# Twelve weight subtractions change engine, and the order of the first loads changes

## The diff under test

The subtraction for the low half moves from GpSimd's program to VectorE's, for all pieces. In the first four items ScalarE and VectorE take pieces 0 to 3 after stages 3, 8, 14 and 20 of that list (before 3, 7, 11 and 15). In the queue an item's load goes in between the pieces 2 and 3, 3 and 4, 4 and 5.

```diff
@@ SyncE
             load_item(3)
             load_weight(0, 2)
+            load_item(4)
             load_weight(0, 3)
-            load_item(4)
+            load_item(5)
             load_weight(0, 4)
-            load_item(5)
+            load_item(6)
             load_weight(0, 5)
-            for m in range(6, ITEMS):
+            for m in range(7, ITEMS):
                 load_item(m)
@@ GpSimd
-            def split_weight(r, g):
-                _, hi, lo, _ = wpiece(g)
-                po.wait_ge(s_whi, n_w(r, g))
-                engine.tensor_tensor(lo, wstage(g), hi.bitcast(F32), ALU.subtract).then_inc(s_wlo)
...
-            stages(attention_stages(0), {3: 0, 7: 1, 11: 2, 15: 3})
+            stages(attention_stages(0))
@@ ScalarE
-            stages(attention_stages(0), {3: 0, 7: 1, 11: 2, 15: 3})
+            stages(attention_stages(0), {3: 0, 8: 1, 14: 2, 20: 3})
@@ VectorE
+            def split_weight(r, g):
+                _, hi, lo, _ = wpiece(g)
+                ve.wait_ge(s_whi, n_w(r, g))
+                engine.tensor_tensor(lo, wstage(g), hi.bitcast(F32), ALU.subtract).then_inc(s_wlo)
...
+                    if s in extra:
+                        split_weight(0, extra[s])
...
-                    if b * NC + c + 2 < TILES:
-                        split_tile(r, b * NC + c + 2)
+                    t = b * NC + c
+                    if t + 2 < TILES:
+                        split_tile(r, t + 2)
+                    if t % 3 == 2 and t // 3 < 2 * KD:
+                        split_weight(r, 2 * KD + 2 + t // 3)
...
+                        if r == 0 and n == 0 and f in (1, 3):
+                            split_weight(0, 4 + f // 2)
+                        if n + 1 == HALVES and f in (2, 5):
+                            split_weight(r, 2 * KD + f // 3)
...
-            stages(attention_stages(0))
+            stages(attention_stages(0), {3: 0, 8: 1, 14: 2, 20: 3})
```

More of the change, by code:

```diff
@@ L368, in decay_queries, with stages @@
                                      fs[:, i, :].unsqueeze(1).broadcast_to([ROWS, 2, HT]), ALU.mult).then_inc(s_qd)
-            def stages(at, extra=()):
-                for s, what in enumerate(at):
+            def stages(at):
+                for what in at:
                     if what[0] == "score" and what[2] == 0 and what[1] + 2 < ITEMS:
                         decay_queries(what[1] + 2)
-                    if s in extra:
-                        split_weight(0, extra[s])
             def power(r, n):
@@ L388, in block1 @@
                             stages(PLAN.get(n * NF + f, ()))
-                        if r == 0 and n == 0 and f in (1, 3):
-                            split_weight(0, 4 + f // 2)
                         if n + 1 < HALVES and f == STATS_AT:
@@ L395, in block1 @@
                             engine.partition_all_reduce(worst_all[:, :], worst1[:, :], P, RMAX).then_inc(s_worst_all)
[L396 to L399, removed]
             for dst, value in ((least[:, :], DECAY_MIN), (half[:, :], -0.5), (worst[:, :], 0.0), (qs[:, :, :, :], 0.0)):
@@ L410, in _ @@
             with engine.If(bad != 0):
-                for g in range(2 * KD):
-                    split_weight(1, g)
                 block1(1)
@@ L610, in states, with stages @@
                 engine.tensor_tensor(state[:, p, g0:g0 + chunks, :], sums[:, 0:chunks, :], ends, ALU.mult).then_inc(s_state)
-            def stages(at):
-                for what in at:
+            def stages(at, extra=()):
+                for s, what in enumerate(at):
                     m = what[1]
@@ L806, in _ @@
             with engine.If(bad != 0):
+                for g in range(2 * KD):
+                    split_weight(1, g)
                 recurrent()
```

## The program it belongs to

```python
state = f[:, :, t, :, None] * state + einsum('bhd,bhe->bhde', k[:, :, t], v[:, :, t])   # gated linear attention,
y[:, :, t] = einsum('bhd,bhde->bhe', q[:, :, t], state)                                  # 4 batches, 8 heads, 768 steps
...
ch = np.maximum(xn @ w_ch1, 0.0) @ w_ch2        # block 1: layer norm, 384 -> 1536 -> 384, x + ch
...
h = np.maximum(xt @ w_tok1, 0.0) @ w_tok2       # token mixing, 768 -> 256 -> 768
u = x + h.transpose(0, 2, 1)
h2 = np.maximum(u @ w_ch1, 0.0) @ w_ch2         # block 2: 384 -> 1536 -> 384, u + h2
```

## The kernel as it stood

| what | value |
|---|---|
| time, median of 3 | 908.88 us |
| the profiled execution's own time / its span | 908.86 / 906.9 us |
| mean granted clock of TensorE | 0.973 |
| TensorE matmul busy | 845.8 us (93%) |
| VectorE busy | 431.1 us (48%) |
| ScalarE busy | 208.0 us (23%) |
| GpSimd busy | 123.5 us (14%) |

### Its profile

The page is one execution under the profiler, slowest core; times in us unless marked ns, Lnnn a source line. Parts: engine busy times, 40 slices in busy tenths (PEclk is TensorE's granted clock), DMA queues, the critical chain, the costliest instruction groups (busy, mean ns, idle before and its releaser), DMA issues.

```text
span 906.9 us, 13103 instructions
## 1 busy us (share of the span) xinstructions
PE 845.8 (93%) x5472; PEld 816.7 (90%) x5472; DVE 431.1 (48%) x858; ACT 208.0 (23%) x415; POOL 123.5 (14%) x63
## 2 busy tenths in 40 slices
PE   2659999999999999999999968999999999999997
PEld 2549899999999999999999967989999999999996
DVE  6866676664765747657332277522232222322221
ACT  2312222221222222222122253122112121211210
POOL 4523321110202112112001154000000000000000
PEclk9859999999999999999999988999999999999999
DMA  6350211111112121221000221000000000000000
GB/s 188 99 154 30 80 35 30 57 29 58 35 53 57 30 57 29 58 64 64 1 1 1 70 73 67 1 1 1 27 27 1 27 1 27 27 1 27 1 27 30
DMA packets 34259, 37.23 MB, mean 41 GB/s; under 512 B 15761, under 2 KB 33169, under 8 KB 34193
## 3 DMA queue, kind: packets, MB, share of 16 engines
q1 hardware_dynamic: 34192, 36.32, 13.2%
HBM read 31.59 MB, written 4.72 MB: 40 GB/s over the span
## 4 chain that ended last, share of the span: by engine, by line
PE 87%; DVE 4%; issue 2%; POOL 2%; DMA 2%; ACT 1%; SPq 1%; POOLq 0%
PE bank L934 12%; PE bank L919 11%; PE bank L921 11%; PE bank L920 11%; PE bank L936 11%; PE bank L935 11%; PE bank L839 4%; PE bank L861 4%; PE bank L867 3%; DVE xs_lo L699 2%; PE bank L907 2%; PE bank L876 1%; PE bank L850 1%; DMA fs<-in_f_t 1%; PE bank L979 1%
## 5 line engine op out<-in xcount | busy, mean ns | idle before, releaser
L680 DVE SCALAR_TENSOR_TENSOR hid_lo<-bank,hid_hi 128x384 fp32r<-128x384 f32 x192 | 107.0, 557 | 355.0 <-ACT hid_hi L482 355.0
L934 PE MATMUL bank<-w_hi,hid_hi 128*128 128x384 f32 x576 | 200.1, 347 | 0.0
L919 PE MATMUL bank<-act_hi,w_hi 128*128 128x384 f32 x576 | 197.5, 343 | 2.5 <-DVE act_lo L672 1.4
L482 ACT ACTIVATE hid_hi<-bank 128x384 fp32r<-128x384 f32 x192 | 94.4, 492 | 443.0 <-PE bank L921 443.0
L921 PE MATMUL bank<-act_hi,w_lo 128*128 128x384 f32 x576 | 193.9, 337 | 0.0
L920 PE MATMUL bank<-act_lo,w_hi 128*128 128x384 f32 x576 | 193.5, 336 | 0.0
L936 PE MATMUL bank<-w_hi,hid_lo 128*128 128x384 f32 x576 | 193.2, 335 | 0.0
L935 PE MATMUL bank<-w_lo,hid_hi 128*128 128x384 f32 x576 | 192.8, 335 | 0.0
L934 PEld LDWEIGHTS bank<-w_hi,hid_hi 128*128 128x128 f32 x576 | 108.3, 188 | 4.1 <-issue 3.7
L919 PEld LDWEIGHTS bank<-act_hi,w_hi 128*128 128x128 f32 x576 | 109.0, 189 | 3.2 <-DVE act_lo L672 1.7
L920 PEld LDWEIGHTS bank<-act_lo,w_hi 128*128 128x128 f32 x576 | 109.0, 189 | 0.0
(11 more groups left out here) (66 smaller groups left out, 727.7 us busy)
## 6 DMA issues: line engine op xcount, KB each, us to landing
fs<-in_f_t SPq DMA_DIRECT2D x32, 168.0 KB, 2.4
ks<-in_k_t SPq DMA_DIRECT2D x32, 168.0 KB, 2.5
qs<-in_q_t SPq DMA_DIRECT2D x64, 72.0 KB, 2.4
vs<-in_v_n SPq DMA_DIRECT2D x32, 144.0 KB, 2.5
stage<-in_w_ch SPq DMA_DIRECT2D x6, 768.0 KB, 4.8
stage<-in_m_ch SPq DMA_DIRECT2D x6, 768.0 KB, 4.4
out<-o_sb SPq DMA_DIRECT2D x24, 192.0 KB, 2.0
stage<-in_w_tok SPq DMA_DIRECT2D x2, 768.0 KB, 6.4
```

The source lines that it names most:

```text
L482: engine.activation(hid_hi[:, t % HID, :], src[:, 0:HT], ACT.Relu).then_inc(s_hid_hi)
L680: engine.scalar_tensor_tensor(hid_lo[:, t % HID, :], src, 0.0, hid_hi[:, t % HID, :].bitcast(F32), ALU.max, ALU.subtract).then_inc(s_hid)
L919: engine.matmul(pb[:, 0:HT], w1_hi[:, k, cols], hi, start=k == 0, stop=False)
L934: engine.matmul(dst, hid_hi[:, i, cols], w2_hi[:, f, :], start=f == 0, stop=False)
```

## On the chip

The kernel now needs 2.6% less time.

The changed kernel took 886.1 us (median of 4 runs, 885.16 to 888.1) against 909.16 us (4 runs of the kernel before on the same chip, 908.8 to 912.21): 23.1 us less, a ratio of 0.9742, 95% interval 0.9715 to 0.9769. The profiled execution took 888.1 us with a span of 886.2 us; it is the slowest of the four, 2.0 us above their median, so the two profiles show 20.7 us of the gain. It is fourteen subtractions that moved, and not twelve: twelve of block 1 and block 2 (`w_lo`) and two of the mixing (`t_lo`).

What follows compares the result with a forecast made beforehand. The kernel was taken as bound by TensorE except in two places, the first four items (start) and the mixing, and the change acts in both. The sum was 909 - 9 - 11 = 889 us, range 882 to 898 us.

Steps and rivals of the forecast that it cites:

- The rival: Idle-subtraction run: GpSimd's 3.45 us against VectorE's 1.75 us made low and staging halves late; 885 to 888 us, no chance given.
- The claim that VectorE stands still beside GpSimd's subtraction: First four items and mixing: state update 6.03 us beside two subtractions, 0.31 us without; three xs_lo 7.70 us.
- An estimated 1.7 us for one subtraction on VectorE: Each moved subtraction: about 1.7 us on VectorE, estimated by size from 0.55 us for 384 columns.
- Start, about 9 us: First four items: state updates return some 10 us, four subtractions add 6.8 us, waits go; block 1 starts 9 us sooner.
- a little over 2 us of piece handling: Start: time behind the 3.79 us wait, expected to go once items 4 and 5 come early enough.
- The four subtractions inside block 1 would cost nothing: Inside block 1: the four subtractions fit in VectorE's idle time.
- Mixing, 11 of 19 us lost: Mixing: 183 matmuls took 50 us where 31 us are needed, 19 us lost; 11 us taken as returning.
- The fear that pieces 10 and 11 would be waited for as loads: Mixing: these pieces may now be waited for as loads, one reason not all 19 us return; no separate size.
- The other side, 924 us: Whole kernel: VectorE's stalls are its own and stay, twelve 1.7 us subtractions added; chance 0.03 slower by over 0.2%.

## Review

### Why the prediction was right

The forecast was 889 us, from 909 - 9 (start) - 11 (mixing), with a range of 882 to 898 us; measured were 886.1 us. The gain was 23.1 us by the medians, where the forecast had 20.

**The main cause of the gain** is that GpSimd no longer holds up VectorE. In the rows shown here, an instruction of VectorE with two operands in SBUF that came while GpSimd ran its two-operand subtraction did not get through before that was done, however short it was. Before the change a state update of 0.3 us took 6.03 us beside two such subtractions, and three `xs_lo` (the low halves of three tiles, 1.49 us afterwards) took 7.70 us, three times over in the mixing. The number that shows it as a cause: idle subtractions on GpSimd, for which nothing waits, put into the changed kernel, brought it from about 886 us back to 905.3 us, and the mixing from 58.9 us to 70.6 us. Memsets in the same places, 3.3 us at a place where the idle subtraction takes 2.11 us, cost nothing (886.55 us).

The rival was that GpSimd takes twice as long and gives its results late. The idle work shows that the standing still is enough without it, as nobody took a result there. In the mixing this had no part: TensorE was idle for 12.3 us there before the change, 10.4 us of it behind xs_lo, and neither it nor VectorE or ScalarE ever waited for a weight half or a load. At the start it did have one: the load of item 4 stood in the queue behind a piece that waited for a subtraction, and that is what the new order of the loads took away.

The Trainium skill, SBUF — State Buffer, section "🔬 SBUF: two separate sides", describes this as an exclusive lock on a port pair shared by VectorE and GpSimd, which for a VectorE instruction with two SBUF inputs matters only against a GpSimd operation that reads SBUF. This case's runs agree on both points: 5.31 us for three xs_lo beside the subtractions, 1.49 us beside the memsets.

**The claim that VectorE stands still beside GpSimd's subtraction** held, as above. VectorE did 14 pieces more and its busy time fell, from 431.1 to 423.7 us.

**An estimated 1.7 us for one subtraction on VectorE**: 1.75 us measured, against 3.45 us (the median) on GpSimd. The 0.55 us for 384 columns, scaled by size alone, would have given 2.2 us; 1.7 us comes out when the 0.31 us for 144 columns is used as well, which makes 0.001 us for each column more. The Trainium skill, GPSIMD Engine Reference, section "3.1 Elementwise — side-by-side cycle accounting", has a ratio of 1.96 for an fp32 addition of two tensors with 2048 columns; the ratio here, at 1536 columns, is 3.45 / 1.75 = 1.97.

**Start, about 9 us**: 8.6 us measured at the first norm, but that the two are so close is in part luck. The load of item 2 came 2.6 us later in the profiled execution of the changed kernel than in that of the kernel before. Counted from VectorE's decay of item 2 on, which needs that load, the start became 11.2 us shorter, and in the run with idle memsets, where that load was not late, the first norm came at 51.60 us, 10.8 us sooner than before the change. So the forecast was some 2 us small here. The terms: three state updates gave back 2.96 + 2.64 + 6.03 - 3 x 0.31 = 10.7 us (forecast 10); four subtractions on VectorE each hold back what follows by 1.67 us, 6.7 us in all (6.8); and three waits went, 3.79 and 0.34 us for items 4 and 5 and the 2.80 us before the statistics of block 1, 6.9 us (5.8). That makes 10.9 us; the rest was not followed.

One term was described wrongly: "a little over 2 us of piece handling" behind item 5 is no such thing, but that wait before the statistics, where VectorE waits for TensorE's last products and ScalarE's copy of them. There the forecast had nothing for the clock: it was granted at 0.50 (1.2 GHz) between 53 and 56 us before, and at 1.00 in the stretch that answers to it (46 to 49 us) of the changed kernel. How much of the 2.80 us is the clock was not measured.

The two parts belong together here, which the forecast had only in its walk through both at once. The new order of the loads alone took 906.1 us against 910.3 us, its start 4.2 us shorter. The move to VectorE alone took 899.2 us, and its start was 1.8 us longer than before: VectorE got to items 4 and 5 sooner, and their loads, queued behind pieces that wait for a subtraction, kept it for 5.8 and 5.5 us. Its mixing had the whole gain, 58.9 us.

**The four subtractions inside block 1 would cost nothing**: from the first norm to the residual adds that end block 1 it took 457.7 us before and 457.5 us after.

**Mixing, 11 of 19 us lost**: 11.7 us. On VectorE the three groups of stretched xs_lo gave back 3 x (7.70 - 1.49) = 18.6 us, and its six subtractions took 6 x 1.67 = 10.0 us of that again, which is why not all returned; its busy time fell by the difference, 8.6 us. On TensorE the idle time fell by 6.6 us, and its 299 matmuls took 5.1 us less, with the granted clock at 2.4 GHz throughout where it had been at 1.2 GHz for part of the time: 14 matmuls in 2 us at full clock, 8 in 2 us at half. The clock fell after stretches in which TensorE stood nearly still behind VectorE (0.30 us busy of 2), and in the run with idle subtractions, where TensorE waited for xs_lo for 9.3 us again, the mean clock of the mixing was 0.93. The fear that pieces 10 and 11 would be waited for as loads was not borne out: ScalarE took both without a wait for a load.

**The other side, 924 us** (the stalls are VectorE's own, and twelve subtractions come on top) is refuted by the state update of 0.31 us. Its count was off as well: fourteen subtractions moved.

### What to carry to other kernels

When a short VectorE instruction with two SBUF operands shows a duration many times its usual one, look at what GpSimd runs in that moment: if both end together, as here, the time is probably GpSimd's, and work that reads SBUF, moved to GpSimd "for free", is paid for by VectorE. Putting idle work of the same kind on GpSimd tests it. Compare minimum, median and maximum of one line before trusting a busy share (here 0.257, 0.307 and 6.027 us for the state update); a busy VectorE may be standing still.

Where loads share an in-order queue, an item's load behind one that waits for an engine inherits that wait. Here making the engine faster only moved the wait, until the order was changed too. So test two such parts together as well as alone.

When a forecast and one profile agree to half a microsecond, look whether that execution is a usual one: this one was 2.0 us above its kernel's median.

### What was not expected of the hardware

The load of item 2's gates (the forget factors of the attention) landed at different times in programs whose queue is the same up to there: ScalarE could start on it at 16.78, 16.82, 17.10 and 17.21 us in four of the profiled executions, and at 19.38 and 19.09 us in the other two (the changed kernel and the one with idle subtractions). It goes through to the first norm: 51.60 us in the run with idle memsets against 53.76 us in the changed kernel, whose profiled execution is also the slowest of its four. Whether this makes the spread of 3 us between executions was not tested; against it, the profiled execution with idle subtractions had the late load too and took 904.66 us, below its kernel's median of 905.31 us.

GpSimd's remaining work, the decay of the queries, also reads SBUF, and seems to stretch VectorE now and then: the decayed keys took 2.18 us in place of 0.55 us once, at 13.7 us of the run with memsets. What this costs in all was not measured.
